# TensorE counts the tokens' places in their classes; VectorE's scan and strided sum are dropped

## The diff under test

- The one-hot over classes is written in four parts, from a full table of class numbers `c_all` in place of a broadcast column.
- TensorE counts each class by column with 28 products of one column (`oh[:, c, :]` as weights, ones as the moving side). VectorE copies the counts to 16 bits; a product with ones gives the sums by class.
- In seven PSUM banks (four classes each) TensorE adds up three products: a triangle times the one-hots (tokens of the class in the same column on lower partitions), the column counts times a triangle over the columns (earlier columns), and 128 times the first block of the class. That is each token's place if it is of the class; tokens are then numbered column by column.
- VectorE multiplies the banks by the one-hot, one bank at a time, and adds the classes up in five adds in place of one strided reduction. The scan and the pass that added the offsets are gone.
- The starts are turned with one-column products in place of transposes; cells and expert ids move to bank 7.
- The last two slot matrices move behind the counting: the seventh behind the starts, the eighth behind the cells. ScalarE's exponential for the gates comes before the sixth matrix's low half, and the reciprocal of the gates before the counts.

```diff
--- before.py
+++ after.py
-        c_minus = sb("c_minus", [P, NCL], F16)
         col_iota = sb("col_iota", [P, FP + LC])
...
-        keep = sb("keep", [P, NCL, T], F16)
+        c_all = sb("c_all", [P, NCL, T], F16)
+        tri16 = sb("tri16", [P, P], F16)
+        ones16 = sb("ones16", [P, P], F16)
+        row128 = sb("row128", [1, P], F16)
+        col16 = sb("col16", [T, NCL], F16)
+        first16 = sb("first16", [1, NCL], F16)
...
-        spot = [CR * KP + 4 * KS]
+        spot = [2 * F]
...
-            step(g.iota(c_minus[:, :], pattern=[[1, NCL]], base=-99, channel_multiplier=0,
+            step(g.iota(c_all[:, :, :], pattern=[[1, NCL], [0, T]], base=-99, channel_multiplier=0,
                         allow_small_or_imprecise_dtypes=True))
...
-            step(g.memset(keep[:, :, :], 1.0))
-            step(g.memset(keep[:, :, 0:1], 0.0))
+            step(g.tensor_copy(tri16[:, :], tri[:, :]))
+            step(g.memset(ones16[:, :], 1.0))
+            step(g.memset(row128[:, :], float(P)))
...
             a_high(0)
-            for e in range(1, E):
+            for e in range(1, E - 2):
                 a_high(e)
                 a_low(e - 1)
-                if e == E - 2:
-                    act.wait_ge(m_diff, 1)
-                    a.activation(gm[:, 2, :], gm[:, 2, :], ACT.Exp).then_inc(m_exp, 1)
+            act.wait_ge(m_diff, 1)
+            a.activation(gm[:, 2, :], gm[:, 2, :], ACT.Exp).then_inc(m_exp, 1)
+            a_low(E - 3)
+            a_high(E - 2)
+            a_high(E - 1)
+            a_low(E - 2)
             a_low(E - 1)
 
...
-            step(v.tensor_tensor(oh[:, :, :], c_minus[:, :].unsqueeze(2).to_broadcast([P, NCL, T]),
-                                 cls.unsqueeze(1).to_broadcast([P, NCL, T]), ALU.is_equal))
-            step(v.tensor_tensor_scan(rank[:, :, :].rearrange("p c t -> p (c t)"),
-                                      keep[:, :, :].rearrange("p c t -> p (c t)"),
-                                      oh[:, :, :].rearrange("p c t -> p (c t)"), 0.0, ALU.mult, ALU.add))
-            v.tensor_copy(cnt[:, 0, :], rank[:, :, T - 1:T].rearrange("p c o -> p (c o)")).then_inc(cnt_ready, 1)
-            dve.wait_ge(off_ps, 1)
-            step(v.tensor_copy(cnt[:, 1:3, :].rearrange("p a e -> p (a e)"), ps[:, 6, 0:2 * NCL]))
+            part = NCL // 4
+            for k in range(4):
+                v.tensor_tensor(oh[:, part * k:part * (k + 1), :], c_all[:, part * k:part * (k + 1), :],
+                                cls.unsqueeze(1).to_broadcast([P, part, T]), ALU.is_equal).then_inc(oh_ready, 1)
+            dve.wait_ge(m_exp, 1)
+            step(v.tensor_scalar(gm[:, 3, :], gm[:, 2, :], 1.0, EPS, ALU.add, ALU.add))
+            v.reciprocal(gm[:, 3, :], gm[:, 3, :]).then_inc(gate_inv, 1)
+            dve.wait_ge(col_ps, 1)
+            v.tensor_copy(col16[:, :], ps[0:T, 7, 0:NCL]).then_inc(col_ready, 1)
+            dve.wait_ge(sum_ps, 1)
+            step(v.tensor_copy(cnt[:, 2, :], ps[:, 7, NS:NS + NCL]))
             cnt_i = cnt[:, 18:20, :].bitcast(I32)
             step(v.tensor_scalar(cnt[:, 3, :], cnt[:, 2, :], P - 1.0, None, ALU.add))
             step(v.tensor_copy(cnt_i, cnt[:, 2:4, :]))
...
             for r in range(2):
                 step(v.tensor_tensor_scan(cnt[:, 6 + r, :], ones[:, 0:NCL], cnt[:, 4 + r, :], 0.0, ALU.mult, ALU.add))
             step(v.tensor_tensor(cnt[:, 8:10, :], cnt[:, 6:8, :], cnt[:, 4:6, :], ALU.subtract))
+            v.tensor_copy(first16[:, :], cnt[0:1, 9, :]).then_inc(first_ready, 1)
             step(v.tensor_scalar(cnt[:, 10:12, :], cnt[:, 6:10:2, :], float(FP), None, ALU.min))
             step(v.tensor_tensor(cnt[:, 12, :], cnt[:, 10, :], cnt[:, 11, :], ALU.subtract))
             step(v.tensor_tensor(cnt[:, 13, :], cnt[:, 5, :], cnt[:, 4, :], ALU.subtract))
             step(v.tensor_tensor(cnt[:, 14:16, :], cnt[:, 7:10:2, :], cnt[:, 10:12, :], ALU.subtract))
             v.scalar_tensor_tensor(cnt[:, 16, :], cnt[:, 12, :], -float(P), cnt[:, 2, :], ALU.mult, ALU.add
                                    ).then_inc(starts_ready, 1)
-            step(v.scalar_tensor_tensor(cnt[:, 17, :], cnt[:, 9, :], float(P), cnt[:, 1, :], ALU.mult, ALU.add))
-            step(v.tensor_scalar(cnt[:, 17, :], cnt[:, 17, :], -1.0, None, ALU.add))
-
-            step(v.tensor_tensor(rank[:, :, :], rank[:, :, :], cnt[:, 17, :].unsqueeze(2).to_broadcast([P, NCL, T]),
-                                 ALU.add))
-            step(v.tensor_tensor(rank[:, :, :], rank[:, :, :], oh[:, :, :], ALU.mult))
+
+            for k in range(NCL // 4):
+                dve.wait_ge(rank_ps, k + 1)
+                v.tensor_tensor(rank[:, 4 * k:4 * k + 4, :], ps[:, k, 0:4 * T].rearrange("p (c t) -> p c t", c=4),
+                                oh[:, 4 * k:4 * k + 4, :], ALU.mult).then_inc(rank_used, 1)
             dve.wait_ge(starts_ps, 1)
-            step(v.tensor_copy(ctr[:, :, :].rearrange("p a q -> p (a q)"), ps[0:NCL, 5, :]))
-            v.tensor_copy(cls_col[:, 6:8], ps[0:NCL, 7, 0:2 * P].rearrange("p (a q) -> p a q", a=2)[:, :, 0]
-                          ).then_inc(sums_ready, 1)
+            step(v.tensor_copy(ctr[:, :, :], ps[0:NCL, 7, 450:454].unsqueeze(2).to_broadcast([NCL, 4, P])))
+            v.tensor_copy(cls_col[:, 6:8], ps[0:NCL, 7, 454:456]).then_inc(sums_ready, 1)
             v.tensor_scalar(past[:, 0:FP], col_iota[0:NCL, 0:FP], ctr[:, 0, 0:1], None, ALU.is_ge).then_inc(past_ready, 1)
             v.tensor_scalar(past[:, FP:], col_iota[0:NCL, FP:], ctr[:, 1, 0:1], None, ALU.is_ge).then_inc(past_ready, 1)
-            step(v.tensor_reduce(pos_f, rank[:, :, :].rearrange("p c t -> p t c"), AX.X, ALU.add))
+            dve.wait_ge(rank_used, NCL // 4)
+            step(v.tensor_tensor(rank[:, 0:14, :], rank[:, 0:14, :], rank[:, 14:28, :], ALU.add))
+            step(v.tensor_tensor(rank[:, 0:7, :], rank[:, 0:7, :], rank[:, 7:14, :], ALU.add))
+            step(v.tensor_tensor(rank[:, 0:3, :], rank[:, 0:3, :], rank[:, 3:6, :], ALU.add))
+            step(v.tensor_tensor(rank[:, 0:2, :], rank[:, 0:2, :], rank[:, 2:7:4, :], ALU.add))
+            step(v.tensor_tensor(pos_f, rank[:, 0, :], rank[:, 1, :], ALU.add))
             step(v.tensor_copy(pos_i[:, 0, :], pos_f))
             step(v.tensor_scalar(pos_i[:, 1, :], pos_i[:, 0, :], P - 1, None, ALU.bitwise_and))
             step(v.tensor_scalar(pos_i[:, 0, :], pos_i[:, 0, :], 7, None, ALU.arith_shift_right))
             step(v.tensor_copy(pos_h[:, :, :], pos_i[:, :, :]))
             dve.wait_ge(cell_ps, 1)
-            step(v.tensor_tensor(cell_of[:, :, :], ps[:, 4, 0:FP + LC].unsqueeze(2).to_broadcast([P, FP + LC, HH]),
+            step(v.tensor_tensor(cell_of[:, :, :], ps[:, 7, 64:64 + FP + LC].unsqueeze(2).to_broadcast([P, FP + LC, HH]),
                                  col_iota[:, :].unsqueeze(2).to_broadcast([P, FP + LC, HH]), ALU.add))
-            dve.wait_ge(m_exp, 1)
-            step(v.tensor_scalar(gm[:, 3, :], gm[:, 2, :], 1.0, EPS, ALU.add, ALU.add))
-            v.reciprocal(gm[:, 3, :], gm[:, 3, :]).then_inc(gate_inv, 1)
 
             def hots(g, par):
 
...
             row_s = row_id[:, PRE:].rearrange("p (s x) -> p s x", x=2)
             v.tensor_copy(row_id[:, 0:PRE], id_f[:, 0:PRE]).then_inc(tab_ready, 1)
             v.tensor_copy(row_s[:, :, 0], id_f[:, PRE:FP]).then_inc(tab_ready, 1)
-            eid_p = ps[0:1, 4, 256:256 + 2 * FP].rearrange("p (k b) -> p k b", k=2)
+            eid_p = ps[0:1, 7, 208:208 + 2 * FP].rearrange("p (k b) -> p k b", k=2)
             eid_s = eid[:, 2 * PRE:].rearrange("p (s x) -> p s x", x=3)
             dve.wait_ge(sums_ps, 1)
             step(v.tensor_copy(cls_col[:, 8:12], ps[0:NCL, 7, 444:448]))
...
-            for e in range(E):
+            def slot_matrix(e):
+
                 n = 2 * E + e
                 pe.wait_ge(w1s_in[n % WR], 16 * (n // WR + 1))
                 if e >= 3:
...
                                        w1s(n)[:, c, half * BANK:(half + 1) * BANK], start=c == 0, stop=c == 1,
                                        skip_group_check=True)
                 mm.then_inc(a_ps, 1)
+            for e in range(E - 2):
+                slot_matrix(e)
                 if e:
                     less_high(e - 1)
-            less_high(E - 1)
+            less_high(E - 3)
             pe.wait_ge(gl_evac, QGROUPS)
-            pe.wait_ge(cnt_ready, 1)
-            t_.matmul(ps[:, 6, 0:NCL], tri[:, :], cnt[:, 0, :], start=True, stop=True)
-            t_.matmul(ps[:, 6, NCL:2 * NCL], ones[:, :], cnt[:, 0, :], start=True, stop=True).then_inc(off_ps, 1)
-
-
+            for c in range(NCL):
+                if c % (NCL // 4) == 0:
+                    pe.wait_ge(oh_ready, c // (NCL // 4) + 1)
+                mm = t_.matmul(ps[0:T, 7, c:c + 1], oh[:, c, :], ones16[:, 0:1], start=True, stop=True)
+            mm.then_inc(col_ps, 1)
+            pe.wait_ge(a_lo, E - 2)
+            for k in range(NCL // 4):
```

(33 more changed lines are left out.)

## The computation

```python
x = attn(x, weight)                       # per-head causal average over 7 taps
logits = x @ phi                          # soft MoE: 14336 tokens, 32 slots, 8 experts
d, c = softmax(logits, 0), softmax(logits, 1)
slot_out[e] = relu((d.T @ x)[e] @ w1[e]) @ w2[e]
x = c @ slot_out

logits = x @ w_gate                       # top-2 MoE over the result
noisy = logits + log1p(exp(x @ w_noise)) * noise
top2 = argpartition(-noisy, 2, axis=1)[:, :2]
w = softmax(noisy at top2)
for e in range(8):
    for k in range(2):
        mask = top2[:, k] == e
        out[mask] += w[mask, k] * (relu(x[mask] @ m_w1[e]) @ m_w2[e])
```

## Baseline

| | |
|---|---|
| time, median of 3 | 1003.48 us (1002.29 to 1003.96) |
| the profiled execution's own time | 1008.85 us |
| its span | 1007.1 us |
| granted TensorE clock, mean | 0.963 |
| PE, PEld busy | 942.5 us (94%), 739.0 us (73%) |
| DVE busy | 633.9 us (63%) |
| ACT, POOL busy | 461.7 us (46%), 342.4 us (34%) |
| chain that ended last | PE 91%, DVE 4%, issue 2%, DMA 1%, POOL 1% |

### One profiled run, no edit

How to read it: one execution, slowest core, us unless ns; L and a number is a source line. 1 busy time by engine, 2 the same in 40 slices (tenths; PEclk the granted TensorE clock), 3 DMA queues, 4 the chain that set the end, 5 groups by cost and what they waited for, 6 DMA issues and landing times.

```text
span 1007.1 us, 25913 instructions
## 1 busy us (share of the span) xinstructions
PE 942.5 (94%) x7871; PEld 739.0 (73%) x7872; DVE 633.9 (63%) x1363; ACT 461.7 (46%) x975; POOL 342.4 (34%) x358
## 2 busy tenths in 40 slices
PE   6999989989999476999999999999999999999995
PEld 6999989982573233787877777777777777777774
DVE  3223352346239995988777776776777777777773
ACT  2222221221015253555556665666666556556663
POOL 4000000010000022343355555554555565565552
PEclk9999999999979677999999999999999999999998
DMA  7456877686424012333333333333334444444441
GB/s 232 126 184 193 223 239 228 220 282 177 137 63 128 0 77 53 87 95 98 96 111 108 110 110 110 113 110 106 114 109 111 112 106 109 111 107 109 110 116 35
DMA packets 75147, 127.49 MB, mean 127 GB/s; under 512 B 10540, under 2 KB 43772, under 8 KB 73176
## 3 DMA queue, kind: packets, MB, share of 16 engines
q1 hardware_dynamic: 58936, 108.78, 36.3%
q0 software_dynamic: 15248, 17.49, 8.6%
q10 hardware_dynamic: 912, 0.52, 0.2%
HBM read 63.49 MB, written 16.86 MB: 80 GB/s over the span
## 4 chain that ended last, share of the span: by engine, by line
PE 91%; DVE 4%; issue 2%; DMA 1%; POOL 1%; ACT 0%; another core or an unknown queue 0%; SPq 0%; DVEq 0%; PEldq 0%; ACTq 0%; POOLq 0%
PE ps L1398 30%; PE ps L1402 15%; PE ps L1377 10%; PE ps L1157 10%; PE ps L1206 4%; PE ps L1208 4%; PE ps L1315 3%; PE ps L1238 3%; PE ps L1150 3%; PE ps L1352 2%; PE ps L1265 2%; PE ps L1367 2%; PE ps L1295 1%; PE ps L1431 1%; DVE d_win L944 1%
## 5 line engine op out<-in xcount | busy, mean ns | idle before, releaser
L641 ACT ACTIVATE x_ring<-ps 128x512 f16<-128x512 f32 x472 | 256.3, 598 | 210.3 <-PE ps L1377 187.4
L1398 PE MATMUL ps<-w2hl,x_ring 128*128 x1888 | 346.9, 327 | 1.9 <-DVE x_ring L1101 1.1
L1091 DVE SCALAR_TENSOR_TENSOR x_ring<-ps,x_ring 128x512 f16<-128x512 f32 x472 | 302.8, 683 | 9.8 <-ACT x_ring L641 4.0
L1398 PEld LDWEIGHTS ps<-w2hl,x_ring 128*128 128x128 f16 x1888 | 176.3, 97 | 95.8 <-issue 6.2
L511 POOL DMA_INDIRECT stage<-pay_rows,row_id x151 | 149.6, 991 | 258.4 <-PE ps L1377 161.1
L1402 PE MATMUL ps<-w2hl,x_ring 128*128 x1888 | 194.6, 246 | 1.1 <-DVE x_ring L1091 1.1
L521 POOL DMA_INDIRECT out_rows<-x_ring,row_id x151 | 169.8, 1125 | 59.7 <-issue 41.7
L1402 PEld LDWEIGHTS ps<-w2hl,x_ring 128*128 128x128 f16 x1888 | 163.1, 98 | 32.2 <-DVE x_ring L1091 1.8
L1377 PE MATMUL ps<-c,x_ring 96*128 96x128 f16 x1888 | 145.5, 220 | 2.4 <-DVE c L1084 2.4
L1084 DVE COPY c<-ps 96x256 f16<-96x256 f16 (+1 forms) x151 | 39.0, 258 | 142.9 <-PE ps L1367 127.5
L1377 PEld LDWEIGHTS ps<-c,x_ring 96*128 96x128 f16 x1888 | 122.5, 98 | 2.7 <-issue 2.6
(11 more groups left out here) (292 smaller groups left out, 720.0 us busy)
## 6 DMA issues: line engine op xcount, KB each, us to landing
x_ring<-a_room SPq DMA_DIRECT2D x236, 192.0 KB
x_ring<-in_x SPq DMA_DIRECT2D x14, 1536.0 KB, 6.8
stage<-in_moe_w SPq DMA_DIRECT2D x26, 768.0 KB, 9.2
a_room<-in_moe_w SPq DMA_DIRECT2D x12, 768.0 KB, 11.2
gate_room<-in_moe_w SPq DMA_DIRECT2D x8, 768.0 KB, 10.6
stage<-pay_rows,row_id POOLq DMA_INDIRECT x151
out_rows<-x_ring,row_id POOLq DMA_INDIRECT x151
pay_rows<-x_ring SPq DMA_DIRECT2D x1, 1904.0 KB, 5.9
```

Source lines behind the costliest of these rows:

```text
L641: a.activation(hh[:, m % 2, 4 * half:4 * half + 4, :].rearrange("p j q -> p (j q)"), ps[:, 2 + 2 * (m % 2) + half, :], ACT.Relu).then_inc( ...
L1091: last = v.scalar_tensor_tensor(hl[:, m % 2, 4 * half:4 * half + 4, :].rearrange("p j q -> p (j q)"), ps[:, 2 + 2 * (m % 2) + half, :], 0. ...
L1398: t_.matmul(ps[:, 6 + b % 2, 0:2 * D], hh[:, m % 2, j, :], w, start=k == 0 and j == 0, stop=False)
```

## Measured

Faster: a run takes 0.8% less time than it did.

The changed kernel takes 994.74 us (median of 4, 993.67 to 995.87) against 1003.62 us before (median of 4): a ratio of 0.992, interval 0.9907 to 0.9932, so 8.9 us faster.

The account below looks back on a forecast made before the run. VectorE, with TensorE mostly waiting for it, was taken to bound the stage up to the first lookup, which moves the kernel's end. A 7 us gain at full clock less 2.2 for the clock gives 4.8: 998.7 us, range 994.8 to 1003.2.

Parts of the forecast that it names:

- VectorE's part: Before the first lookup: scan, one pass and gates' reciprocal go, comparison and sum shrink; 14.3 us less, one-hots 9 us sooner.
- TensorE's counts in place of the scan: In the counting: class sums reach VectorE after TensorE's counts, some 5 us behind the comparison.
- ScalarE sets the first lookup: Ahead of the lookups: ScalarE copies the last two slot matrices before scaling one-hots; first lookup at 350.5 us, full clock.
- The clock: TensorE during counting: falls to 0.50, back midway in the first of the two moved matrices; some 2.2 us lost.
- The lookups: Lookups keep their pace; with the first ones' pace steady again, the gain at full clock is 7 us.
- The strongest way to the other side: Clock stays 0.50 through both moved matrices, each near 7 us; first lookup at 358.5 us, time 1005; slower: 0.10.
- the gain equals the work taken from VectorE: Rival for dead work put back on VectorE: one for one, 10.1 us later, 1004.8 us; no chance given.
- it is the gates: Rival for the reciprocal moved alone: moving the gates is most of the gain, 998 us or less; no chance given.
- the move of two slot matrices costs more than it gives: Rival for all eight matrices ahead of the counting: ScalarE is late, 994.7 us or less; no chance given.

## Looking back

### Why the direction was right and the size too small

**Main cause.** The kernel is 8.9 us faster because the chain from the classes to the first lookup is shorter: from the start of VectorE's comparison to its first one-hots of places 22.95 us in place of 31.35, to the first lookup 27.94 in place of 33.72, and the 14 lookups take 28.32 us in place of 29.64. Together the first block's product comes 7.0 us sooner after the comparison (65.44 us against 72.48). With the gates' reciprocal moved alone the kernel before gained 2.1 us (1000.73 against 1002.85), 1.7 of it in this stage, so most of it comes from the counting on TensorE with the slot matrices behind it. Where the matrices stand is a large part of that: with all eight ahead of the counting, the first block's product came 3.6 us later than in the changed kernel, up to 1.4 us of it by a late entry of TensorE in that execution. The scan itself was not the last to end before: VectorE had its counts 0.8 us before TensorE, busy with the matrices, took them up. By this trace a shorter scan alone would have gained nothing; no run tested it.

The remaining 1.8 us of the median are not assigned: the kernel before ran between 998.64 and 1004.2 us in 26 executions beside the experiments, 7 of them under 1000 us and the others above 1001, while all four that the 8.9 us are measured from lay above 1002. Medians of four carry an uncertainty of that order.

**VectorE's part** (forecast: 14.3 us of work less, the one-hots 9 us sooner). Near: 8.4 us, in part by luck. The comparison took 2.00 us (forecast 1.9), the five adds 4.05 us from 341.23 to 345.28 (forecast 3.7, though 3024 elements at the pace of the 3.42 us pass over 3136 are 3.3); the seven products with the one-hot out of PSUM took 3.80 us where one pass took 3.42, which the sum had left out. The luck is in the counting: its new length was put 1.9 us too short, and VectorE was taken to be busy without a pause before, while it had waited 1.33 us for TensorE behind the scan. The stretch from the comparison to the counts fell from 8.3 to 6.9 us, 1.4 us, where the forecast had the scan's 6.7 less 5.

**TensorE's counts in place of the scan** (forecast: the class sums 5 us behind the comparison). Too small: 6.9 us, from 326.21 to 333.08. The triangle products waited for ScalarE until 330.22 us, whose copy stood behind the gates' exponential and its table load (1.58 us), and ran at a clock of 0.50 for 2.79 us. With TensorE's two waits for ScalarE filled with unused products they took 1.50 us and the sums came 5.7 us behind the comparison.

**ScalarE sets the first lookup** (forecast: its copies of the last two matrices, first lookup at 350.5 us with a full clock, about 2.2 us later with a low one, hence 352.7). Right in kind: ScalarE ended its copies at 350.85 us, 2.9 us after the first one-hots were ready, and the lookup started at 352.15. With ScalarE scaling the first one-hots ahead of its copies of the low halves of these two matrices the lookup came 2.0 us sooner. With the gates' reciprocal put back on VectorE's path it did not move (27.82 us against 27.94), and with a scan and a pass of 10.1 us, whose results are not used, put back on VectorE it moved by 3.9.

**The clock** (forecast: down to 0.50 in the counting, back midway in the first moved matrix, 2.2 us lost). Right in kind: the mean over 328 to 336 us was 0.57, and the matrix took 5.37 us where the last matrix of the kernel before took 3.60. But it fell twice, with a full stretch from 336 to 338 us between. What the forecast also left out is that TensorE waits for VectorE as well: with unused products in its first two waits TensorE came to a wait of 1.53 us for VectorE's small operations, the clock fell behind that one, and nothing was won (995.29 us). How much the clock cost all in all stays open, as no run had it full throughout. The Trainium skill, page "TensorE: Matmul & The Clock Gate", section "What's actually happening", says that half rate is the default state and that activity releases it; the trace agrees, as products took half as long (1.50 against 2.79 us) once the wait ahead of them was filled.

**The lookups** (forecast: they keep their pace). Right for a steady group, 2.0 us both times. But the 14 groups took 28.32 us in place of 29.64. In the kernel before, the first of them ran beside GpSimd's products of the gates, at 0.95 us per one-hot operation; in the changed one these products end before 335 us, and the operations took 0.73. Moving the gates alone gave the 28.32 us in the kernel before. In the changed kernel it takes either: with GpSimd's products put back beside the one-hots the lookups still took 28.32 us, as VectorE was ahead of ScalarE. Of these 1.3 us the forecast had about 0.5, within its 7 us for a full clock. The Trainium skill, page "SBUF — State Buffer", section "Who interferes with whom", states that a VectorE instruction with two SBUF inputs contends with a GpSimd instruction that reads SBUF; the trace agrees, 0.95 against 0.73 us for the same one-hot operation.

**The step that was mis-sized** is the way to the first lookup, together with the lookups. The forecast had the first lookup 4.3 us sooner and 0.5 us for the lookups; measured from the comparison they are 5.8 and 1.3 us, less 0.1 behind them, 7.0 in all. That the first lookup stood where it was forecast (352.15 against 352.7 us) is luck: the stage began 1.0 us later in the profiled execution after than in the one before, and the way from the comparison was 1.5 us shorter than the forecast made it (27.94 us against 352.7 - 323.24 = 29.5). Which part of that way was put too long, the counting, the matrices or the loss to the clock, the runs do not show. The forecast was made in absolute times, and such differences between executions, up to 2.9 us at the start of the stage, are as large as the terms that it summed.

**The strongest way to the other side** (both matrices at 0.50, 1005 us) did not occur: the eighth matrix ran at the full clock, 3.67 us. With the unused 10.1 us put back on VectorE the seventh took 6.11 us, and the kernel was still faster than before (999.36 us, 1002.28 for the kernel before on that chip).

**Rivals.** That the gain equals the work taken from VectorE is refuted: 10.1 us of such work put back cost 3.9 us in the stage. That it is the gates is refuted by 2.1 us for them alone in the kernel before; put back in the changed kernel they cost nothing in the stage of the profiled execution, though the time of 996.33 us against 994.74 leaves a small loss open. That the move of two slot matrices costs more than it gives is refuted: with all eight ahead of the counting the first lookup came 3.5 us later, up to 1.4 us of it a later start of TensorE in that execution, and the kernel took 998.93 us. Not tested alone are the comparison from a full table and the five adds in place of one reduction (1.4 and 1.3 us in the timelines).

### What to carry to other kernels

When work is taken from the engine that sets a stage, look for the engine that comes next and count only up to it: here VectorE was 8.4 us quicker, and the first lookup came 5.8 us sooner because ScalarE's copies were then last. Work that can wait (here the last two slot matrices) is better put behind what others wait for, and its consumers with it: two copies of ScalarE in front of the first one-hots cost 2 us. Compare stages from a common event inside them and not from the start of the span, as the early part of this kernel moved by up to 2.9 us between executions.

### What the runs showed of the hardware that was not expected

- The passes over blocks, with the same instructions, took 611.4 us in one profiled execution of the kernel before and between 604.0 and 605.1 us in the profiled executions of the seven other kernels; the clock was 1.00 in both and TensorE was busy 98.95 of 100 us against 100. What sets the slower rhythm was not found.
- Some of VectorE's small operations took more than twice their time beside GpSimd's products, 0.47 us for 128x56 against 0.22; all of them from the counts to the next pass took 4.48 us in place of 3.34. Moving GpSimd's work off one stretch puts this on another.
- With TensorE's earlier waits filled, a single wait of 1.53 us, ended at 332.24 us and behind dense products, was followed by a clock that was 1.00 until 333.0 us and 0.50 from 333.2 us on, while products ran; the seventh matrix took 6.29 us against 3.67 for the eighth at the full clock.
